# Attention with two MLPs on one core: the order of early values and early transposes in TensorE's turn

### What is the reference?

```python
def _attn_ref(q, k, v, n_global, n_local):        # q, k, v: (2, 8, 768, 64)
    scores = scale * np.matmul(q, k.transpose(0, 1, 3, 2))
    is_global = pos[None, :] < int(n_global)       # 8 keys
    is_local = (rel >= 0) & (rel < int(n_local))   # 96 keys
    scores = scores + bias[None, :, :, :]          # -slope of the head * distance
    scores = np.where(is_global | is_local, scores, -1000000000.0)
    a = np.exp(scores - np.max(scores, axis=-1, keepdims=True))
    a = a / (np.sum(a, axis=-1, keepdims=True) + 1e-09)
    return np.matmul(a, v)

def reference(...):
    x = attn_out.transpose(0, 2, 1, 3).reshape(1536, 512)
    h = x @ w_in                                   # 512 x 2048
    x = np.maximum(0.01 * h, h) @ w_out            # 2048 x 512
    h = x @ w_in2
    P = a[0] + a[1] * h + a[2] * h**2 + a[3] * h**3
    Q = 1.0 + |b[0]| * |h| + |b[1]| * h**2
    return (P / (Q + 1e-06)) @ w_out2
```

### What was edited?

In each of TensorE's turns from s = 4 to s = 19 the two calls change places: the values of pair s-4 stand ahead of the transposes of pair s-3. The turns of the other engines and the order behind the loop stay as they are.

```diff
@@ -767,10 +767,10 @@
                     early_scores(s)
                     if s == 3:
                         keep_busy(3)
+                    if s >= 4:
+                        early_values(s - 4)
                     if s >= 3:
                         transpose_p(s - 3)
-                    if s >= 4:
-                        early_values(s - 4)
                 transpose_p(AHEAD - 3)
                 early_values(AHEAD - 4)
                 transpose_p(AHEAD - 2)
```

### What does the profiler show before the change?

The page is one execution under the profiler, slowest core; times in us unless marked ns, Lnnn a source line. Parts: engine busy times, 40 slices in busy tenths (PEclk is TensorE's granted clock), DMA queues, the critical chain, the costliest instruction groups (busy, mean ns, idle before and its releaser), DMA issues.

```text
span 618.9 us, 9581 instructions
## 1 busy us (share of the span) xinstructions
PE 609.9 (99%) x2998; PEld 499.2 (81%) x2998; DVE 438.8 (71%) x968; ACT 356.3 (58%) x788; POOL 465.9 (75%) x601
## 2 busy tenths in 40 slices
PE   7999999999999999999999999999999999999997
PEld 5568888888788888888888888888888888888885
DVE  6984776767777776542222399889888888888885
ACT  5753555555656656332221387666777666767664
POOL 6988998888788888876676676676676677677672
PEclk9999999999999999999999999999999999999999
DMA  9849337512121210023332200000010000100001
GB/s 224 214 123 233 105 113 209 145 36 68 35 68 39 75 43 17 6 69 103 102 95 83 96 1 2 0 1 1 12 58 1 1 0 1 69 1 0 2 1 68
DMA packets 63320, 38.97 MB, mean 63 GB/s; under 512 B 8480, under 2 KB 57632, under 8 KB 63264
## 3 DMA queue, kind: packets, MB, share of 16 engines
q1 hardware_dynamic: 61664, 37.51, 21.3%
q10 hardware_dynamic: 1600, 0.79, 0.5%
HBM read 34.08 MB, written 3.15 MB: 60 GB/s over the span
## 4 chain that ended last, share of the span: by engine, by line
PE 94%; DVE 2%; DMA 1%; POOL 1%; SPq 1%; ACT 1%; issue 0%
PE ps L697 42%; PE ps L727 41%; PE ps L627 3%; PE ps L611 2%; PE ps L640 2%; DMA w_raw<-in_moe_w_in_dram 1%; PE ps L594 1%; PE ps L653 1%; PE ps L655 1%; PE ps L654 1%; POOL arena L515 1%; SPq L342 0%; DVE arena L1193 0%; DVE arena L1181 0%; DVE ps L1196 0%
## 5 line engine op out<-in xcount | busy, mean ns | idle before, releaser
L697 PE MATMUL ps<-xT_hi,wi_lo 128*128 128x512 f32 x384 | 152.4, 397 | 0.0
L697 PE MATMUL ps<-xT_lo,wi_hi 128*128 128x512 f32 x384 | 150.2, 391 | 0.0
L697 PE MATMUL ps<-xT_hi,wi_hi 128*128 128x512 f32 x384 | 149.9, 390 | 0.0
L489 POOL TENSOR_TENSOR wi_lo<-w_raw,wi_hi 128x512 fp32r<-128x512 f32 x96 | 124.4, 1295 | 7.9
L501 POOL TENSOR_TENSOR wo_lo<-w_raw,wo_hi 128x512 fp32r<-128x512 f32 x94 | 122.2, 1300 | 7.8
L484 POOL TENSOR_SCALAR wi_hi<-w_raw 128x512 fp32r<-128x512 f32 x96 | 59.8, 623 | 47.7 <-PE ps L697 45.4
L499 POOL TENSOR_SCALAR wo_hi<-w_raw 128x512 fp32r<-128x512 f32 x94 | 60.0, 638 | 45.2 <-PE ps L727 45.2
L1172 DVE TENSOR_TENSOR g_lo<-ps,g_hi 128x512 fp32r<-128x512 f32 x93 | 63.9, 687 | 32.9 <-ACT g_hi L935 32.6
L935 ACT ACTIVATE g_hi<-ps 128x512 fp32r<-128x512 f32 x93 | 56.0, 602 | 52.1 <-DVE ps L1164 46.0
L697 PEld LDWEIGHTS ps<-xT_hi,wi_hi 128*128 128x128 f32 x384 | 72.2, 188 | 14.8 <-issue 0.8
L697 PEld LDWEIGHTS ps<-xT_lo,wi_hi 128*128 128x128 f32 x384 | 72.1, 188 | 14.2 <-issue 0.2
(11 more groups left out here) (95 smaller groups left out, 1146.1 us busy)
## 6 DMA issues: line engine op xcount, KB each, us to landing
w_raw<-in_moe_w_in_dram SPq DMA_DIRECT2D x32, 256.0 KB, 2.8
w_raw<-in_moe_w_out_dram SPq DMA_DIRECT2D x32, 256.0 KB, 3.0
arena<-in_k_dram SPq DMA_DIRECT2D x59, 64.0 KB, 2.3
arena<-in_q_dram SPq DMA_DIRECT2D x56, 64.0 KB, 2.3
arena<-in_v_dram SPq DMA_DIRECT2D x12, 256.0 KB, 4.7
out_dram<-arena SPq DMA_DIRECT2D x12, 256.0 KB, 2.2
arena<-in_v_dram SPq DMA_DIRECT2D x10, 192.0 KB, 3.6
arena<-in_k_dram SPq DMA_DIRECT2D x3, 448.0 KB, 5.3
```

The source lines that it names most:

```text
L489: pool.tensor_tensor(wi_lo[:, n % 2], w_raw[:, n % NF, 0:512], wi_hi[:, n % 2].bitcast(F32), ALU.subtract).then_inc(wi_lo_done, 1)
L697: mm = pe.matmul(dst, ws[:, n % 2, w], xs[:, kd, tok], start=i == 0, stop=i == 3 * KD - 1)
```

### How fast was the old version?

| | us |
|---|---|
| median of 3 executions (lowest, highest) | 620.82 (620.78, 622.13) |
| the profiled execution's own time | 620.99 |
| its span in the profile | 618.9 |
| TensorE busy | 609.9 (99%) |
| GpSimd, VectorE, ScalarE busy | 465.9, 438.8, 356.3 |
| scores of pair 9 begin | 19.57 |
| scores of pair 19 begin | 37.63 |
| first product of the first MLP begins | 42.09 |

### What did the forecast say?

TensorE was taken as the bound, 1.81 us a turn. Loop 2.9 us plus start-up turns 0.4 us, less about 0.6 us given back behind the loop, made +2.7 us: 623.5 us, range 622.6 to 624.5 us.

### Did it help?

Run time went up by 0.59%.

The changed kernel is slower: 624.70 us median (624.15 to 627.68) against 620.82 us, a ratio of 1.0059 with a 95% interval of 1.0034 to 1.0083. Run again beside the experiments it took 624.79 us against 620.97 us, 1.0058 (1.0041 to 1.0075). The profiled execution took 625.2 us, its span is 623.2 us (before: 620.99 and 618.9). That execution began 0.43 us late, with the landing of the first small transfer (4.47 instead of 4.04 us), before any changed instruction; so of the 4.3 us between the two spans about 3.9 belong to the change.

What follows compares the result with a forecast made beforehand.

Steps and rivals of the forecast that it cites:

- a closed loop: From transposes of pair 5 to those of pair 16, eleven rounds of 2.07 us instead of 1.81 us: 2.9 us.
- Which engine sets the pace: In the loop's turns, TensorE is the bound; VectorE's other work of a turn fits beside the 2.07 us round.
- The start-up turns: The smaller turns ahead of the eleven rounds partly wait for GpSimd's scaling anyway; 0.4 us put down for them.
- The tail: Behind the loop, nothing between transposes of pairs 16 and 17, and 0.23 us idle ahead of values: about 0.6 us back.
- Nothing behind absorbs the loss: After the early pairs TensorE is busy without gaps in both products, so the +2.7 us stays whole.
- The rival in the prediction: Start-up turns begin the loop earlier, the copy starts sooner: about 1 us left, 621.8 us; within 0.3% had chance 0.13.

### Why was the prediction right in its mechanism and too small in its size?

**The main cause, a closed loop: right.** The prediction said that with only the scores between a pair's transposes and its values, TensorE would wait for VectorE's copy in every turn, 2.07 us a round instead of 1.81 us, from four durations read in the trace (transposes 0.66, start of a waiting copy 0.03, copy to values 0.79, values 0.59 us). The changed kernel's rounds are 2.07 us, with TensorE idle for 0.20 us ahead of each pair's values, and the eleven rounds between the transposes of pairs 5 and 16 cost 2.97 us of the 3.9 us by which the kernel became slower (620.82 to 624.70 us). This is the main cause. That it is the loop was shown in two ways. With the values of the pair before put in the same place, so that 0.63 us of scores more than in the old order lay between a pair's transposes and its values, the rounds were 1.81 us and the kernel took 620.69 us against 621.13 us before. With VectorE's copy in the changed kernel made twice, 0.73 us more, the round became 2.80 us and the kernel took 632.81 us.

**Which engine sets the pace: right.** The prediction held that VectorE's other work of a turn fits beside the loop. With the copy made twice a count of VectorE's work would have given about 2.4 us a round; it was 2.80 us, and VectorE waited 0.35 us in each. It fits by little, though: in the changed kernel VectorE waited up to 0.29 us for the transposes in some turns and shows no wait in others.

**The start-up turns: wrong, and this is the step that failed.** The prediction put down 0.4 us for the turns up to the transposes of pair 5, on the ground that they partly wait for GpSimd's scaling anyway. They cost 1.67 us. Two parts were missed. First, the values of pair 4 now stand ahead of the transposes of pair 5: that alone is one piece, 0.59 us. The prediction booked the other end of this, the 0.6 us given back when the transposes of pairs 16 and 17 follow each other, and not the entry. Second, TensorE's idle time in these turns grew by about 1.1 us (1.94 less 0.81): before, it stood 0.42 us for a copy and 0.39 us for GpSimd; after, it stood 0.27, 0.46, 0.68 and 0.53 us ahead of the values of pairs 0, 1, 2 and 4, each time for the copy. In these turns VectorE isn't free when the transposes end, so the copy starts later than the 0.03 us of the loop: those of pair 2 end at 15.01 us and their copy starts at 15.79 us. Not all of the 1.67 us is the order's. In the profiles of the changed kernel a small VectorE addition was held until a GpSimd instruction ended, and in the one profile before it was not; with that GpSimd instruction cut in four, the stretch from the transposes of pair 0 to those of pair 5 was 9.05 instead of 9.50 us. But the hold-up also stood in a run that kept the old order in these turns, where the stretch was 8.16 us instead of the 7.85 us before. Like compared with like, the order costs 1.20 us (9.05 less 7.85, without the hold-up) or 1.34 us (9.50 less 8.16, with it); the other 0.3 to 0.5 us are the hold-up's. It seems to go with the moment at which the first weights are there (GpSimd's work on them began 2.26 us behind the transposes of pair 0 in that run and 2.59 us behind them in the profile before), but no run varied that alone. How often the timed executions of the kernel before had the hold-up is not shown, since one of them was profiled.

With the swap in these turns alone the kernel took 622.24 us against 621.13 us, with the swap in the later turns alone 623.98 us.

**The tail: right in size, in part for another reason.** About 0.6 us were to come back behind the loop, from a piece that is already done and from 0.23 us of idle time ahead of the values of pair 16. 0.57 us came back. The piece of 0.59 us accounts for it alone: the idle time ahead of those values did not go, it grew to 0.40 us.

**Nothing behind absorbs the loss: right within 0.2 us.** The first product starts 4.49 us later and the span ends 4.3 us later.

With 1.67 us in place of 0.4 us the sum of +2.7 us becomes +4.0 us against the measured +3.9 us. The forecast of 623.5 us was low by that one term, and the median lies 0.2 us above the upper end of its range.

**The rival in the prediction: wrong way round.** It had the start-up turns begin the loop earlier, so that only about 1 us of loss was left. They added to the loss.

One reading lesson: the profile puts the 0.20 us ahead of the values down to "issue", not to VectorE. Nothing in that label names the copy. It grew to 0.92 us when the copy was lengthened by 0.73 us, and that shows whom TensorE waited for.

### What carries over to other kernels?

When two steps on a busy engine change places, write down for each dependence that leaves the engine and comes back how much of the engine's own work lies between, and compare it with the round trip: here 0.63 us of scores against 0.82 us from the end of the transposes to the start of the values, where before 1.81 us of work lay between. Add the loop up from durations of instructions that had to wait, since one that stood behind other work shows its queue and not its latency. And where the end of a reordered loop gives a piece back, its start has taken that piece first: book both. Before a difference between two profiles is put down to a change, look for it in a run that left that part of the kernel alone: here the long addition stood there too.

### What did the runs show of the hardware?

A small VectorE instruction can be held until a running GpSimd instruction ends, and the profile shows it as a long busy time and not as a wait. The addition of 128x2 float32 values in SBUF, 0.16 us at its shortest, took 0.94 us and 0.91 us in the two profiles of the changed kernel and 1.15 us in a run that kept the old order in the early turns. It ended within 0.05 us of the end of GpSimd's subtraction of 1.28 us (1.27 us in the last) each time. With the subtraction cut into pieces of 0.46 us the addition was 0.17 us in that turn; it started 0.03 us before the end of a piece. The Trainium skill, "SBUF — State Buffer", section "Who interferes with whom", says that VectorE's `tensor_scalar` in a mode with two ports and GpSimd want the same pair of SBUF ports, and that whoever comes first has it for its whole instruction while "the other fully blocks". The traces fit that rule: the one that came second ended with the first, and the addition that had come ahead of GpSimd's instruction, in the profile before, took 0.24 us. Which mode the addition ran in, no run here shows.
